# A mixture-of-experts kernel: a fourth width for the first layer of a pass, and the second layer of a three-tile pass written once

## What was changed

The size code of an expert's third tile, which VectorE computes, gets a fourth value: 0 for no third tile, 1 for up to 64 rows in it, 2 for 65 to 96, 3 for more. TensorE's program gets a first layer of 352 columns for code 2. The second layer of a pass of three tiles, which stood once under each width, stands once behind all of them. The body of the two-tile pass keeps its form. VectorE executes one instruction more, which the next one waits for.

```diff
             link(vec.tensor_scalar(extra[:, :], counts, float(P * (SIDE - 1)), None, ALU.is_gt))
-            vec.scalar_tensor_tensor(out=third_i[:, :], in0=counts, scalar=float(P * (SIDE - 1) + HALF),
+            link(vec.scalar_tensor_tensor(out=extra[:, :], in0=counts, scalar=float(P * (SIDE - 1) + HALF),
+                                          in1=extra[:, :], op0=ALU.is_gt, op1=ALU.add))
+            vec.scalar_tensor_tensor(out=third_i[:, :], in0=counts, scalar=float(P * SIDE - HALF // 2),
                                      in1=extra[:, :], op0=ALU.is_gt, op1=ALU.add).then_inc(sizes_ready, 1)
             first_lower(1)
...
-            def step(n, size, c, spared=0):
+            def step(n, size, c):
 
                 if c < FC:
-                    first_layer(n, P * size - spared, c)
+                    first_layer(n, P * size, c)
+                later_step(n, size, c)
+
+            def later_step(n, size, c):
+
                 by_tiles = isinstance(n, int) and n == E - 1
...
-                return pe.value_load(third_i[0:1, n:n + 1], min_val=0, max_val=2)
+                return pe.value_load(third_i[0:1, n:n + 1], min_val=0, max_val=3)
...
-                        with pe.If(third > 1):
-                            step(n, SIDE, c)
-                        with pe.If(third < 2):
-                            with pe.If(third > 0):
-                                step(n, SIDE, c, HALF)
+                        with pe.If(third > 0):
+                            if c < FC:
+                                with pe.If(third < 2):
+                                    first_layer(n, P * SIDE - HALF, c)
+                                with pe.If(third > 1):
+                                    with pe.If(third < 3):
+                                        first_layer(n, P * SIDE - HALF // 2, c)
+                                    with pe.If(third > 2):
+                                        first_layer(n, P * SIDE, c)
+                            later_step(n, SIDE, c)
                         with pe.If(third < 1):
                             step(n, SIDE - 1, c)
```

## What the kernel has to compute

```python
x = attn_out.transpose(0, 2, 1, 3).reshape(B * S, H * D)     # 2304 x 512
expert_idx = np.argmax(x @ w_gate, axis=1)                   # 8 experts
...                                                          # gate_w: softmax weight of the chosen expert
h = np.maximum(np.einsum('ecd,edf->ecf', disp, w1), 0.0)     # 512 -> 1024, disp: the rows of expert e
y = np.einsum('ecf,efd->ecd', h, w2)                         # 1024 -> 512
out[i] = gate_w[i] * y[expert_idx[i], pos[i]]                # capacity 576 rows per expert
```

## Baseline

| | |
|---|---|
| median of 3 runs | 392.94 us (392.62 to 393.62) |
| the profiled execution, its time | 392.7 us |
| its span in the profile | 390.9 us |
| TensorE matmul (PE) busy | 375.1 us, 96% |
| TensorE weight load (PEld) busy | 324.2 us, 83% |
| VectorE (DVE) busy | 252.2 us, 65% |
| ScalarE (ACT) busy | 202.0 us, 52% |
| GpSimd (POOL) busy | 144.5 us, 37% |
| mean granted TensorE clock | 0.994 of full speed |

### Profiler output for the unedited kernel

How to read it: one execution, slowest core, us unless ns; L and a number is a source line. 1 busy time by engine, 2 the same in 40 slices (tenths; PEclk the granted TensorE clock), 3 DMA queues, 4 the chain that set the end, 5 groups by cost and what they waited for, 6 DMA issues and landing times.

```text
span 390.9 us, 8488 instructions
## 1 busy us (share of the span) xinstructions
PE 375.1 (96%) x2978; PEld 324.2 (83%) x2978; DVE 252.2 (65%) x797; ACT 202.0 (52%) x535; POOL 144.5 (37%) x192
## 2 busy tenths in 40 slices
PE   7999999998999999999999999999999999999990
PEld 7787788786877677989999989889899899989980
DVE  6788677799988673867966546556768674441120
ACT  2978878886887613645634424534646544311100
POOL 7548989935742542232050023034051340020011
PEclk9999999999999999999999999999999999999997
DMA  8999999999751112877685365554787664010001
GB/s 167 201 308 196 231 235 223 263 262 212 169 107 42 43 29 73 268 242 229 200 283 169 119 226 167 179 185 159 238 271 225 195 214 154 3 47 25 2 21 55
DMA packets 81324, 64.87 MB, mean 166 GB/s; under 512 B 63982, under 2 KB 63982, under 8 KB 81264
## 3 DMA queue, kind: packets, MB, share of 16 engines
q1 hardware_dynamic: 73600, 52.19, 49.9%
q0 software_dynamic: 3840, 11.03, 8.6%
q10 hardware_dynamic: 3824, 0.80, 1.1%
HBM read 54.56 MB, written 11.02 MB: 168 GB/s over the span
## 4 chain that ended last, share of the span: by engine, by line
PE 79%; POOL 10%; DVE 5%; issue 2%; ACT 1%; DVEq 0%; POOLq 0%
PE ps L1483 59%; PE ps L1341 4%; PE ps L1314 4%; POOL weights_sb L617 4%; PE ps L1280 3%; PE ps L1352 3%; PE ps L1476 2%; POOL probsT L624 2%; PE ps L1322 2%; POOL v_step L605 2%; POOL weights_sb L616 2%; PE ps L1457 1%; DVE ps L907 1%; DVE probs L920 1%; PE ps L1398 0%
## 5 line engine op out<-in xcount | busy, mean ns | idle before, releaser
L1483 PE MATMUL ps<-rowsT_hi,weights_sb 128*128 128x256 f32 (+2 forms) x512 | 118.2, 309 | 0.9 <-DVE rowsT_lo L1161 0.9
L1483 PE MATMUL ps<-weights_sb,hiddenT 128*128 128x512 f32 x480 | 118.3, 393 | 0.0
L1483 PEld LDWEIGHTS ps<-weights_sb,hiddenT 128*128 128x128 f32 x480 | 88.0, 188 | 16.4 <-DVE hiddenT L1180 0.2
L857 ACT ACTIVATE hiddenT<-ps 128x384 fp32r<-128x384 f32 (+1 forms) x64 | 30.6, 478 | 115.9 <-PE ps L1483 102.6
L1483 PEld LDWEIGHTS ps<-rowsT_hi,weights_sb 128*128 128x128 f32 x512 | 87.0, 188 | 2.5 <-issue 1.4
L1188 DVE TENSOR_TENSOR weights_sb<-raw,weights_sb 128x1024 fp32r<-128x1024 f32 x56 | 68.5, 1223 | 17.7 <-ACT weights_sb L845 15.6
L1483 PE MATMUL ps<-rowsT_lo,weights_sb 128*128 128x256 f32 (+2 forms) x256 | 78.2, 306 | 0.0
L1180 DVE SCALAR_TENSOR_TENSOR hiddenT<-ps,hiddenT 128x384 fp32r<-128x384 f32 (+1 forms) x64 | 34.5, 540 | 59.4 <-ACT hiddenT L857 57.3
L845 ACT ACTIVATE weights_sb<-raw 128x1024 fp32r<-128x1024 f32 x56 | 58.9, 1052 | 0.0
L682 POOL DMA_INDIRECT gathered<-x_rows,src_row x21 | 22.0, 1049 | 92.8 <-DVE weight_now L1174 88.2
L743 ACT ACTIVATE probs<-probs,mins 128x128 f32<-128x128 f32 x144 | 55.7, 393 | 0.4 <-DVE mins L920 0.4
(11 more groups left out here) (174 smaller groups left out, 491.6 us busy)
## 6 DMA issues: line engine op xcount, KB each, us to landing
raw<-in_moe_w SPq DMA_DIRECT2D x64, 512.0 KB, 5.1
q_rows<-in_q SPq DMA_DIRECT2D x16, 256.0 KB, 5.9
v_rows<-in_v SPq DMA_DIRECT2D x16, 256.0 KB, 5.7
x_rows<-x_sb SPq DMA_DIRECT2D x16, 256.0 KB, 4.9
k_rows<-in_k SPq DMA_DIRECT2D x14, 256.0 KB, 6.2
k_rows<-in_k ACTq DMA_DIRECT2D x2, 256.0 KB, 6.8
v_rows<-in_v SPq DMA_DIRECT2D x4, 128.0 KB, 5.6
v_front<-in_v SPq DMA_DIRECT2D x4, 128.0 KB, 6.2
```

The source lines that it names most:

```text
L857: nc.scalar.activation(hiddenT[0][c % RINGED][:, 0:P * size], hiddenT_ps(c, P * size), ACT.Relu).then_inc(hiddenT_hi, 1)
L1483: ins = te.matmul(dst, left[a], right[c], start=first and n == 0, stop=last and n == 2)
```

## On the chip

Run time went down by 1.1%.

The changed kernel took 388.96 us (median of 5 runs, 388.73 to 389.24), the kernel before 392.89 us in the same series. The ratio is 0.9893, with a 95% interval of 0.9879 to 0.9907: 1.1% faster, 3.9 us.

What follows compares the result with a forecast made beforehand. The prediction took TensorE's unbroken matmul stream to bound the kernel. Its sum, 392.9 - 2.5 (two narrower passes) + 0.2 (branches), gave 390.6 us; it predicted 390.7 us, between 389.0 and 392.6 us.

Steps and rivals of the forecast that it cites:

- What bounds the kernel: Experts' part, about 153 to 381 us: TensorE's matmuls run with 0.0 us idle, so time cut there comes off the end.
- The price of one narrower pass: First layer at 352 columns: 0.160 us a matmul, 96 matmuls each saving 0.013 us, 1.25 us per pass.
- How many passes gain: Of three passes at 384 columns, two likeliest to narrow, one or three quite possible, none unlikely: 1.25, 2.5 or 3.75 us.
- the same sum: Whole kernel: 392.9 us before, less 2.5 us for two narrower passes, plus 0.2 us for branches, gives 390.6 us.
- The instruction on VectorE: Size code on VectorE: one linked instruction of about 0.2 us falls into 1.71 us of idle time and costs nothing.
- The branches: TensorE's wide passes: two or three further tests per chunk and a boundary between the layers, priced at 0 to 0.3 us.
- its case for a slower kernel: New boundaries break TensorE's stream: 3.8 us lost in four wide passes, one pass gaining 1.25 us, 395.5 us; slower had chance 0.08.

## Afterwards

### Why the direction was right and the size fell short

**What bounds the kernel: right.** The prediction held that TensorE's unbroken stream of matmuls sets the time of the experts' part, so that a microsecond taken from it is one off the end. The three passes that changed got 4.09 us shorter, and the span fell by 3.9 us, from 390.9 to 387.0 us, with the first pass beginning 0.26 us later.

**The main cause.** A matmul of the first layer takes 0.160 us from start to start at 352 columns and 0.173 us at 384. There are 96 of them in a pass, and three of the eight passes ran at 384 before: they fell from 34.48, 34.46 and 33.60 us to 33.22, 33.17 and 32.06 us. With the whole change kept but the columns back at 384 the kernel took 393.25 us against 393.17 us before, so it is the width that brings the gain.

**The price of one narrower pass: right for two passes, too low for the last.** The prediction put 352 halfway between the measured intervals at 320 and 384 and came to 1.25 us a pass. Measured were 1.26 and 1.29 us. The last pass gave 1.54 us: its intervals are 0.176 us at 384 columns and 0.159 us at 352. The Trainium skill states in "TensorE: Matmul & The Clock Gate", section "Back-to-back issue gap", that an isolated matmul at full clock takes its columns at 2.4 GHz and 2.5 ns more. An estimate from that figure of the Trainium skill gives 13.3 ns for 32 columns less, and the trace agrees in the first two of the wide passes (0.173 to 0.160 us at a granted clock of 1.00); the last pass shows 17 ns. The rest beyond the columns is some 13 ns in those two passes, not 2.5, in a stream where each matmul has a weight load of its own, and the measurement decides.

**How many passes gain: the step that failed.** The prediction took two of the three wide passes as the likeliest number, since row counts thin out away from their mean, and built its time of 390.7 us on that. All three gained, and the kernel took 388.96 us. The trace of the kernel before shows only that an expert has more than 320 rows, not by how much, since every engine works on full tiles or on the width of the class. When the new width was given to two of the three passes the kernel took 390.63 us against 393.17 us before on the same chip: 2.54 us, where the prediction had 2.5 us for two passes. The failed term is thus the count and in the main not the price: with three passes the same sum ends at 392.9 - 3.75 + 0.2 = 389.35 us, and the other 0.4 us are the last pass's 0.3 us and the 0.2 us set aside for branches, less scatter. The low end of the range, 389.0 us, left three passes hardly any room, though the prediction called three quite possible.

**The instruction on VectorE: right.** The prediction said that it falls into idle time. It took 0.2 us of 1.7 us that VectorE waited for ScalarE anyway.

**The branches: no cost where one was feared, and a value that was missed.** The prediction feared that further tests and a new boundary between the layers could break the stream, and set 0.2 us aside; its case for a slower kernel took 0.12 us for each junction, a figure from no row. No such cost showed: with the whole change in place but the columns at 384, the wide passes took 34.47, 34.46 and 33.61 us against 34.48, 34.46 and 33.60 us before, with six tests for each chunk of the first layer instead of three. The prediction gave the second layer's being written once no value at all, and here it missed something. With 352 columns added and the second layer left under each width the kernel took 390.44 us: all three wide passes gained in full, but one pass of two tiles took 25.31 us instead of 23.88, with TensorE idle for 1.24 us on issue. With the changed kernel plus copies of the second layer that are never executed the time was 390.10 us, against 388.43 us without them on the same chip, and the same pass took 25.31 us again. So the restructuring gains nothing against the three widths of before, but it keeps 1.4 us that a fourth width written in full would have lost. That the added code alone can cost this much is shown; whether by the length of the jump over it or by where the code behind it comes to lie is not. The Trainium skill says in "Runtime: NRT & Kernel Launch", section "Instruction fetch mechanics", that a taken branch whose target lies outside the instructions already fetched has to wait for a fetch. The traces agree as far as they go: TensorE waits on issue in a pass that skips the bodies of three tiles, and the instruction queue moved 54 packets in both kernels with the longer program and 46 in the changed one. No trace here shows the fetch that a jump waits for, so that this is the mechanism is argued and not shown.

What stays open: why the stall comes in one pass of two tiles and not in the others, and why the last pass gains over 0.2 us more than the two other wide ones. No run asks either.

### What to carry to other kernels

Where an engine streams without a gap, the price of a narrower operand can be read from the starts of its instructions at two widths, and it held here to 0.04 us in two passes of 34 us and was 0.3 us too low in the third. How often it is earned depends on the data, and if the trace doesn't tell, each possible count needs its own sum and the range has to hold all that are likely. When a variant is added under a test, keep the bodies that the other variants must jump over short, by writing what the variants share only once, and look for idle time on issue in the passes that do not use the variant.

### What the runs showed of the hardware that was not expected

Two copies of the second layer's code in each chunk, never executed, cost 1.4 us in one pass and 1.7 us of the median, and the instruction queue moved 54 packets instead of 46. The same 1.4 us came as one gap of 1.24 us in the kernel with the second layer under each of four widths, and as three gaps of 0.28, 0.13 and 0.43 us with other small delays in the one with the idle copies. Three further tests for each chunk of a wide pass, where the two layers of a chunk take some 4 us, did not lengthen the pass by more than 0.01 us.
